# The order of ScalarE's copies and exponentials within a head of bucketed attention

**Profile.** How to read it: one execution, slowest core, us unless ns; L and a number is a source line. 1 busy time by engine, 2 the same in 40 slices (tenths; PEclk the granted TensorE clock), 3 DMA queues, 4 the chain that set the end, 5 groups by cost and what they waited for, 6 DMA issues and landing times.

```text
span 783.4 us, 10926 instructions
## 1 busy us (share of the span) xinstructions
PE 741.3 (95%) x3724; PEld 585.2 (75%) x3724; DVE 481.4 (61%) x897; ACT 434.3 (55%) x785; POOL 171.6 (22%) x176
## 2 busy tenths in 40 slices
PE   8988888888788999999999999999999999999998
PEld 4766566656665788888888888888888888888886
DVE  7877766667665788889888988861222312232123
ACT  6766666666665788877666788971221212212121
POOL 3433344444433244300000154450000000000000
PEclk9999999999999999999999999999999999999999
DMA  7454445325310133200000033320000100010001
GB/s 184 119 149 118 112 97 139 93 69 124 73 33 0 45 91 108 81 1 0 0 0 0 25 93 99 107 81 1 1 0 1 54 0 0 0 54 1 1 1 54
DMA packets 35002, 43.22 MB, mean 55 GB/s; under 512 B 4160, under 2 KB 23312, under 8 KB 34960
## 3 DMA queue, kind: packets, MB, share of 16 engines
q1 hardware_dynamic: 34640, 42.15, 20.1%
q10 hardware_dynamic: 320, 0.53, 0.3%
HBM read 26.61 MB, written 3.15 MB: 38 GB/s over the span
## 4 chain that ended last, share of the span: by engine, by line
PE 91%; issue 4%; ACT 2%; DVE 1%; DMA 1%; SPq 0%; DVEq 0%; ACTq 0%
PE y_ps L1031 33%; PE h_ps L954 11%; PE h_ps L955 11%; PE h_ps L956 11%; PE t_ps L916 9%; PE o_ps L934 8%; PE s_ps L902 3%; PE s_ps L906 3%; ACT probs L453 1%; DVE probs L670 1%; ACT pt_second L463 1%; ACT pt_first L463 1%; DMA k_cross<-q_cross 1%; PE p_ps L878 1%; PE o_ps L977 1%
## 5 line engine op out<-in xcount | busy, mean ns | idle before, releaser
L954 PE MATMUL h_ps<-x_hi,slot 128*128 (+1 forms) x384 | 149.8, 390 | 0.0
L955 PE MATMUL h_ps<-x_lo,slot 128*128 (+1 forms) x384 | 149.5, 389 | 0.0
L956 PE MATMUL h_ps<-x_hi,slot 128*128 (+1 forms) x384 | 149.4, 389 | 0.0
L783 DVE SCALAR_TENSOR_TENSOR t_abs<-t_abs,h_ps 128x512 f32<-128x512 f32 x48 | 33.0, 687 | 187.3 <-ACT t_abs L538 187.3
L538 ACT ACTIVATE t_abs<-h_ps,three_col 128x512 f32<-128x512 f32 x48 | 33.1, 689 | 191.6 <-PE h_ps L956 191.6
L419 POOL TENSOR_TENSOR slot<-w_raw,slot 128x512 fp32r<-128x512 f32 x64 | 81.6, 1294 | 207.1 <-ACT slot L479 207.0
L1031 PE MATMUL y_ps<-g_hi,slot 128*128 128x512 f32 x384 | 126.1, 389 | 0.0
L453 ACT ACTIVATE probs<-probs,least 128x768 f32<-128x768 f32 x96 | 89.6, 934 | 55.5 <-DVE probs L670 55.4
L1031 PE MATMUL y_ps<-slot,g_hi 128*128 128x512 f32 x384 | 118.1, 389 | 0.0
L412 POOL TENSOR_SCALAR probs<-probs,row_inv 128x768 f32<-128x768 f32 x96 | 86.5, 905 | 144.1 <-DVE row_inv L675 144.1
L916 PE MATMUL t_ps<-ident,probs 128*128 128x128 f32 x576 | 80.7, 276 | 34.5 <-ACT pt_second L463 17.2
(11 more groups left out here) (85 smaller groups left out, 1101.8 us busy)
## 6 DMA issues: line engine op xcount, KB each, us to landing
w_raw<-in_moe_w_in SPq DMA_DIRECT2D x32, 256.0 KB, 2.7
w_raw<-in_moe_w_out SPq DMA_DIRECT2D x32, 256.0 KB, 2.7
raw<-in_q SPq DMA_DIRECT2D x16, 192.0 KB, 3.2
v_nat<-in_v SPq DMA_DIRECT2D x16, 192.0 KB, 3.3
raw<-in_k SPq DMA_DIRECT2D x15, 192.0 KB, 3.9
k_main<-q_main SPq DMA_DIRECT2D x15, 192.0 KB, 2.6
k_cross<-q_main SPq DMA_DIRECT2D x15, 192.0 KB, 3.0
k_cross<-q_cross SPq DMA_DIRECT2D x15, 192.0 KB, 3.5
```

The source lines that it names most:

```text
L954: mm(h_ps[b][:, :], w_hi, x_hi[:, kt, cols], start=(kt == 0), stop=False)
L955: mm(h_ps[b][:, :], w_hi, x_lo[:, kt, cols], start=False, stop=False)
L956: last = mm(h_ps[b][:, :], w_lo, x_hi[:, kt, cols], start=False, stop=(kt == KT - 1))
```

**Starting point.**

- time, median of 3 runs: 784.82 us (784.66 to 785.08)
- profiled execution: its time, its span: 785.11 us, 783.4 us
- TensorE matmul busy: 741.3 us (95%)
- VectorE busy: 481.4 us (61%)
- ScalarE busy: 434.3 us (55%)
- GpSimd busy: 171.6 us (22%)
- TensorE in the chain that ended last: 91%
- idle before the turning (L916), all of them: 34.5 us
- granted TensorE clock, over the span: 1.0

**Reference program.**

```python
def _attn_ref(q, k, v, proj):
    scale = 1.0 / np.sqrt(D)
    q_bits = (np.einsum('bhsd,dk->bhsk', q, proj) > 0).astype(np.int64)
    k_bits = (np.einsum('bhsd,dk->bhsk', k, proj) > 0).astype(np.int64)
    q_bucket = np.sum(q_bits * powers, axis=-1)      # powers = 2 ** arange(6)
    k_bucket = np.sum(k_bits * powers, axis=-1)
    mask = q_bucket[:, :, :, None] == k_bucket[:, :, None, :]
    scores = scale * np.matmul(q, k.transpose(0, 1, 3, 2))
    scores = np.where(mask, scores, -1000000000.0)
    attn = softmax(scores)                           # over the keys
    return np.matmul(attn, v)

x = attn_out.transpose(0, 2, 1, 3).reshape(1536, 512)
h = x @ w_in                                         # first MLP, 512 -> 2048 -> 512
g = (a[0] + a[1]*h + a[2]*h**2 + a[3]*h**3) / (1 + |b[0]|*|h| + |b[1]|*h**2 + 1e-6)
x = g @ w_out
h = x @ w_in2                                        # second MLP, the same sizes
out = (h * np.clip(h + 3.0, 0.0, 6.0) / 6.0) @ w_out2
```

**Modification.** In `head`, for every step that works on one tile, ScalarE's two instructions trade places: the copy of turned tile n + t - 3 now stands ahead of the exponential of tile n + t. The last exponential of a head, and the copy ahead of it, move from the start of the next head's function to the end of the head's own; they stand in the same place in ScalarE's stream as before. The other engines' programs are the same.

```diff
--- before.py
+++ after.py
@@ -481,9 +481,6 @@
             def head(i, u):
 
                 h, n, j = 2 * i + u, TILES * (2 * i + u), TILES * u
-                if h > 2:
-                    take_turned(n - 4)
-                    exponentials(n - 1, j - 1)
                 exponentials(n, j)
                 take_turned(n - 3)
                 exponentials(n + 1, j + 1)
@@ -494,10 +491,10 @@
                 if early_slot(i) is not None:
                     split_weights(0, early_slot(i), (u,))
                 upper_x(h - 2)
-                for t in range(2, TILES - 1):
-                    take_turned(n + t - 4)
+                take_turned(n - 2)
+                for t in range(2, TILES):
+                    take_turned(n + t - 3)
                     exponentials(n + t, j + t)
-                take_turned(n + 1)
 
             def first_tile(n):
 
@@ -570,8 +567,6 @@
                     seed(n, b)
 
 
-            take_turned(NTILE - 4)
-            exponentials(NTILE - 1, NTILE - 1)
             take_turned(NTILE - 3)
             act.wait_ge(exped, NTILE)
             read_h(0, 0, 0)
```

**Effect.** Change in run time: -4.6%.

| kernel | time, median | ratio to before, 95% interval |
|---|---|---|
| before, the same chip | 784.95 us (784.66 to 785.27) | |
| changed | 749.07 us (748.35 to 749.84) | 0.9543 (0.9526 to 0.9559) |

The changed kernel is 35.9 us or 4.6% faster. The span of the profiled execution fell from 783.4 to 746.6 us, by 36.8 us. By the chain of waits the last weighing (which writes `p_ps`) starts at 221.55 us, where it started at 258.31 us before, so the whole 36.8 us is won before the MLPs, which keep it. The granted TensorE clock is 1.0 over the span in both. The order of two instructions on one engine is all that changed; the lines of the changed kernel carry other numbers behind L500 (L911 is the turning, L665 VectorE's minimum, L680 its copy).

What follows compares the result with a forecast made beforehand. The prediction took VectorE to become the limit of the heads. It summed 0.9 us from the single steps and 0.8 from the weighing to 1.7 us a head, 24 us over 14 heads out of 784.8: 761 us, between 753 and 770.

Steps and rivals of the forecast that it cites:

- the two orders cost two separate waits: In each attention head TensorE waits twice for ScalarE's copy behind an exponential; the first idles 1.23 us, the second looks alike.
- TensorE could win at most 2.8 us a head: Turnings in a head: the next could start some 1.4 us earlier at each of two waits, at most 2.8 us.
- VectorE's step takes 1.76 us and limits the gain to 0.9 us in the four single steps: Four steps of 1.76 us plus a 0.55 us split make 7.6 us against 8.5, securing about 0.9 us a head.
- the phase of the weighing gives another 0.8 us a head: Weighing phase of a head: shrinks as the next turning no longer starts late, less VectorE's lag; estimated 0.8 us.
- VectorE becomes the limit: Single steps of a head: after the swap VectorE's work, 1.76 us a step, sets the pace.
- holding the exponential behind the turning could make the kernel slower, 790 us: ScalarE's exponentials start late, delaying later turnings, 0.4 us a head, 790 us; chance of slower by over 0.2%: 0.04.
- the loop from exponential through reciprocal, normalising and turning back to the copy: In a head's steps this loop takes about 3.5 us and has three steps of 1.76 us, so slowing is unlikely.

**Why the prediction was wrong in size and right in kind.**

**The main cause, as it was measured.** In the kernel before, ScalarE made the newer tile's exponential before it copied the turned tile. ScalarE's rows stand in the order of its program in every trace here, so the copy waited until VectorE had made the newer tile's minimum and until the exponential (0.94 us) was done, although the turned half had been ready for 1.6 us: the copy started 2.13 us after the start of the turning, with the new order it starts after 0.53 us. TensorE may not turn the next tile into the same PSUM bank before that copy, so it stood idle 1.23 us twice in every head. With the copies first TensorE's idle time before the turnings fell from 34.5 to 0.5 us in all, a head went from 15.17 to 12.54 us, and 14 heads of 2.64 us make the 36.8 us by which the span shrank. The kernel went from 784.95 to 749.07 us. A wait cost more than its idle time: in the chain of waits a turning that starts after one counts 0.84 us and one that does not 0.66 us, so the two waits of a head cost 2.8 us, of which 2.64 came back.

**That the two orders cost two separate waits: right.** The prediction spoke of two waits of the same shape in a head, each for a copy that stands behind an exponential. With only the first copy of a head moved ahead of its exponential the kernel took 766.13 us, with only the later ones moved 766.99 us; each saves about half (18.6 and 17.8 us of 35.9), and in each one wait of 1.2 us was left in the trace. With the old order and exponentials over 384 of 768 columns it took 776.49 us: the exponential became 0.32 us shorter and so did each wait, from 1.23 to 0.91 and 0.90 us.

**That TensorE could win at most 2.8 us a head: it held.** It won 2.64.

**That VectorE's step takes 1.76 us and limits the gain to 0.9 us in the four single steps: this is the step that failed.** The sum added the durations of VectorE's rows: 0.96 for the minimum, 0.25 for the accumulator and the reciprocal, 0.55 for the copy. But the rows overlap, and the first of the four steps has no reciprocal. In the changed kernel a minimum starts at 182.70, the reciprocal at 183.59, the copy at 183.66 and the next minimum at 184.12: from start to start 0.89, 0.07 and 0.46, in all 1.42 us. The trace of before already had a whole step without a pause, 1.41 us from minimum to minimum:

```profile
212.92 0.96 DVE L670 TENSOR_SCALAR_CACHE_REDUCE probs<-s_ps 128x768 f32<-128x768 f32 x1
213.80 0.08 DVE L670 DVE_READ_ACCUMULATOR probs<-s_ps 128x1 f32 x1
213.80 0.16 DVE L675 RECIPROCAL row_inv<-row_sum 128x1 f32<-128x1 f32 x1
213.88 0.54 DVE L685 COPY pt_second<-t_ps 128x384 f32<-128x384 f32 x1
214.33 0.94 DVE L670 TENSOR_SCALAR_CACHE_REDUCE probs<-s_ps 128x768 f32<-128x768 f32 x1
```

Four steps and the split of the last output took 6.09 us (179.91 to 186.00), not 7.6, where they had taken 8.50 (208.79 to 217.29): 2.4 us a head in place of 0.9. Over 14 heads the missing 1.5 us make 21 us, more than the whole error of 12 us.

The Trainium skill, Perfetto Trace Analysis, section "DVE / Act Engine Instruction", says that the reported end of such an instruction is the acknowledgement of its writes, while the next one may begin to fetch as soon as the first has finished executing. The trace agrees: the minimum's row is 0.96 us long and the next instruction of VectorE starts 0.89 us after it started; the copy's row is 0.54 us long and the next one starts after 0.46.

**That the phase of the weighing gives another 0.8 us a head: too high.** It gave 0.2 us: from the first minimum of a head to the first one of its single steps it took 6.67 us before (202.12 to 208.79) and takes 6.45 now (173.46 to 179.91). The 0.8 came from no row. By luck it erred the other way and hid 0.6 of the 1.5 us; the sum gave 24 us in place of the 36 measured, and with the right 0.2 it would have given 15.

**That VectorE becomes the limit: right only by a hair.** With a copy of 128 more columns in each single step, which delays VectorE by 0.19 us, the changed kernel took 756.28 us, and the step went from 1.42 to 1.60 us. With two more transposes in each step, 0.22 us of TensorE, it took 758.54 us, and the step went to 1.59 us. So TensorE alone would need 1.37 us and VectorE 1.42: in three of the four single steps VectorE sets the pace by 0.05 us, some 2 us over the 14 heads; in the first one and in the weighing it is TensorE. Some three quarters of the added work on either engine showed in the head time (0.55 of 0.76 us, 0.72 of 0.88), since the two stand so close.

**That holding the exponential behind the turning could make the kernel slower, 790 us: not seen.** The prediction put the loop from exponential through reciprocal, normalising and turning back to the copy at 3.5 us. In the changed kernel it is 2.52 us from the start of an exponential to the end of its tile's normalising (180.91 to 183.43), 0.53 from the turning to the copy and 0.47 for the copy, 3.5 us together, and it fits into the three steps it has, 4.2 us: the turning of that tile starts only at 183.92. ScalarE's idle time before its exponentials fell from 55.5 to 18.1 us.

**What to carry to other kernels.**

When an engine serves two streams, put first the instruction whose input is ready and whose output another engine waits for, and behind it the one that has to wait anyway: here the exponential that waited for its minimum held the copy behind it, and its own length came on top. To price the new limit of an engine, take the distances between starts in a stretch where it ran without a pause, and not the sum of row durations; here the trace of the kernel before had such a stretch. And a term that comes from no row deserves a range, not a place in the sum.

**What the runs showed of the hardware.**

- On VectorE the row of a 128 x 768 minimum is 0.96 us long and costs 0.88 to 0.89 us from start to start; a 128 x 384 copy from PSUM is 0.54 to 0.55 long and costs 0.45 to 0.47; a 128 x 128 copy from PSUM is 0.28 long and costs 0.19. The excess of the row is about 0.08 us at all three sizes.
- A ScalarE exponential with a row sum costs 0.94 us for 768 columns and 0.62 for 384: 0.32 us for 384 columns and 0.30 us fixed, the reading of the accumulator within it. Halving its columns saves a third. The Trainium skill, ScalarE: Activation LUTs, section "What ACT_TABLE_LOAD costs", gives about 280 ns and 0.833 ns a column for an activation whose bias is a column read from memory, an estimate of 0.92 and 0.60 us here. The trace agrees within 0.02 us: the exponentials' own rows are 0.94 and 0.62 us long.
- A turning that waits inside shows no idle time of its own in the row of TensorE's matmuls: six transposes last 0.82 us when nothing holds them, 0.87 to 0.88 in the changed kernel, and 1.04 to 1.07 with more work on VectorE, where only the weight loads' row names the 0.25 us. So a longer group of rows can be the trace of a wait, but not by itself: the turning right behind the weighing lasts 0.87 to 0.88 us in both kernels, with no wait for VectorE named.
